# The fifth pass of every up product over 64 rows of the array

### Which function is being tuned?

```python
def _moe_ref(x, w_in, w_out):
    h = x @ w_in
    neg, pos = h <= -1.0, h >= 1.0
    g = np.where(pos, h, np.where(neg, 0.0, (h + 1.0) ** 2 / 4.0))
    return (g @ w_out).astype(np.float32)

def _moe2_ref(x, w_in, w_out):
    h = x @ w_in
    g = h - np.tanh(h)
    return (g @ w_out).astype(np.float32)

x = _attn_ref(x, weight_gen).reshape(8192, 192)
return _moe2_ref(_moe_ref(x, moe_w_in, moe_w_out), moe2_w_in, moe2_w_out)
```

### Which lines change?

The fifth of the five passes of an up product, low tail weights by the tail input, uses rows 0 to 63 of its weights and of its input, in place of all 128. There are 512 such products. It leaves out the product of the low weights with the low input (rows 64 to 127). The other four passes, the buffers and all waits stay as they are.

```diff
                 for k, (w, v) in enumerate(passes):
                     if c == 0 and m == FIRST and k in (2, 3):
                         pe.wait_ge(x_lo_ready, ph.s * 2 + k - 1)
-                    last = nc.tensor.matmul(bank[:, :], w[m][:, c * P:(c + 1) * P], v[m][b][:, :],
+                    rows = slice(0, TAIL) if k == 4 else slice(0, P)
+                    last = nc.tensor.matmul(bank[:, :], w[m][rows, c * P:(c + 1) * P], v[m][b][rows, :],
                                             start=k == 0, stop=k == 4)
                 last.then_inc(hidden_ready, 1)
```

### Where does the old version spend its time?

One profiled execution on the slowest core, in us unless ns is written; L12 is line 12 of the kernel. 1 busy time (PEld: TensorE's weight loads), 2 busy tenths in 40 slices (PEclk: granted clock), 3 DMA queues, 4 the chain that ended last, 5 costly groups with the idle time before them and its releaser, 6 DMA issues.

```text
span 1192.2 us, 15852 instructions
## 1 busy us (share of the span) xinstructions
PE 1181.7 (99%) x5262; PEld 977.6 (82%) x5262; DVE 1040.0 (87%) x1715; ACT 797.1 (67%) x1411; POOL 41.6 (3%) x42
## 2 busy tenths in 40 slices
PE   8999999999999999999999999999999999999998
PEld 7878788888888888888888888888888888888887
DVE  8999798998989889898998989989898898977765
ACT  5676667677666766667667666676667666677654
POOL 4431000000000000000000000000000000000000
PEclk9999999999999999999999999999999999999999
DMA  8310102011020110202001020110201101010001
GB/s 234 112 50 14 38 2 63 1 20 45 8 58 1 26 39 11 54 1 43 21 16 49 5 61 1 20 45 8 57 1 25 40 11 17 1 27 10 4 1 27
DMA packets 112422, 37.74 MB, mean 32 GB/s; under 512 B 101338, under 2 KB 107990, under 8 KB 112340
## 3 DMA queue, kind: packets, MB, share of 16 engines
q1 hardware_dynamic: 112196, 36.54, 12.9%
q10 hardware_dynamic: 144, 0.20, 0.0%
HBM read 24.89 MB, written 6.29 MB: 26 GB/s over the span
## 4 chain that ended last, share of the span: by engine, by line
PE 91%; DVE 6%; ACT 2%; issue 1%; DMA 0%; SPq 0%; DVEq 0%; ACTq 0%
PE hidden L452 45%; PE sum_tail L487 9%; PE sum_main L483 9%; PE sum_main L486 9%; PE sum_main L482 9%; PE sum_tail L484 9%; DVE act_lo L813 2%; DVE act_full L838 1%; DVE act_full L856 1%; ACT act_hi L624 1%; PE hidden L496 0%; DVE product L736 0%; DMA x_win<-in_x 0%; DVE curve L835 0%; ACT curve L636 0%
## 5 line engine op out<-in xcount | busy, mean ns | idle before, releaser
L624 ACT ACTIVATE act_hi<-act_full 128x512 fp32r<-128x512 f32 x496 | 313.1, 631 | 274.5 <-DVE act_full L838 218.9
L813 DVE TENSOR_TENSOR act_lo<-act_full,act_hi 128x512 fp32r<-128x512 f32 x496 | 340.8, 687 | 55.5 <-ACT act_hi L624 48.4
L838 DVE TENSOR_TENSOR act_full<-hidden,curve 128x512 f32<-128x512 f32 x256 | 174.6, 682 | 42.0 <-ACT curve L636 41.8
L452 PE MATMUL hidden<-in_hi,up_hi 128*128 128x512 f32 x512 | 200.5, 392 | 4.0 <-issue 1.7
L452 PE MATMUL hidden<-in_tail,up_tail_hi 128*128 128x512 f32 x512 | 199.6, 390 | 1.1 <-DVE in_tail L761 1.1
L452 PE MATMUL hidden<-in_lo,up_hi 128*128 128x512 f32 x512 | 199.3, 389 | 0.0
L452 PE MATMUL hidden<-in_hi,up_lo 128*128 128x512 f32 x512 | 199.2, 389 | 0.0
L452 PE MATMUL hidden<-in_tail,up_tail_lo 128*128 128x512 f32 x512 | 199.2, 389 | 0.0
L487 PE MATMUL sum_tail<-act_lo,down_tail 128*128 128x512 f32 x511 | 198.8, 389 | 0.0
L483 PE MATMUL sum_main<-act_hi,down_lo 128*128 128x512 f32 x511 | 198.8, 389 | 0.0
L486 PE MATMUL sum_main<-act_lo,down_hi 128*128 128x512 f32 x511 | 198.8, 389 | 0.0
(11 more groups left out here) (104 smaller groups left out, 1108.6 us busy)
## 6 DMA issues: line engine op xcount, KB each, us to landing
x_win<-in_x SPq DMA_DIRECT2D x14, 960.0 KB
out<-raw_up SPq DMA_DIRECT2D x360, 16.0 KB, 1.5
in_lo<-result SPq DMA_DIRECT2D x224, 16.0 KB, 1.8
raw_down<-in_moe_w_out SPq DMA_DIRECT2D x8, 384.0 KB, 4.7
raw_up<-in_moe_w_in SPq DMA_DIRECT2D x8, 256.0 KB, 3.3
raw_up_tail<-in_moe_w_in SPq DMA_DIRECT2D x16, 128.0 KB, 4.4
logits<-in_weight_gen SPq DMA_DIRECT2D x16, 112.0 KB, 2.1
end_main<-result SPq DMA_DIRECT2D x112, 16.0 KB, 1.8
```

Source lines behind the costliest of these rows:

```text
L452: last = nc.tensor.matmul(bank[:, :], w[m][:, c * P:(c + 1) * P], v[m][b][:, :], start=k == 0, stop=k == 4)
L624: nc.scalar.activation(act_hi[q % 4][:, :], ph.act(q)[:, :], ACT.Copy).then_inc(act_hi_ready, 1)
L813: nc.vector.tensor_tensor(act_lo[q % 4][:, :], ph.act(q)[:, :], act_hi[q % 4][:, :].bitcast(FP32), ALU.subtract).then_inc(act_lo_ready, 1)
L838: nc.vector.tensor_tensor(act_full[q % 2][:, :], h[:, :], c[:, :], ALU.subtract).then_inc(act_ready, 1)
```

### What were the times without the change?

| | |
|---|---|
| time, median of 3 | 1194.08 us (1194.04 to 1194.19) |
| the profiled execution's own time | 1194.04 us |
| span in its profile | 1192.2 us |
| TensorE matmul busy | 1181.7 us (99%) |
| weight loads busy | 977.6 us (82%) |
| VectorE busy | 1040.0 us (87%) |
| ScalarE busy | 797.1 us (67%) |
| matmuls | 5262 |
| granted TensorE clock | 1.00 |

### What did the forecast say?

The prediction took TensorE to bound the kernel almost throughout; 1024 shape changes at a likeliest 0.107 us each add 110 us to 1194 us, giving 1304 us, range 1192 to 1390 us.

### Did it help?

Run time went up by 16.6%.

| | before | after |
|---|---|---|
| time, median of 3 | 1194.08 us | 1392.68 us (1392.48 to 1393.13) |
| the profiled execution's own time | 1194.04 us | 1392.68 us |
| span in its profile | 1192.2 us | 1390.9 us |
| TensorE matmul busy | 1181.7 us | 1385.1 us |
| weight loads busy | 977.6 us | 935.5 us |

The ratio of after to before is 1.1662 (95% interval 1.1647 to 1.1678): the kernel is 198.6 us slower, with the same instructions, half the rows in a tenth of them, and the same clock.

What follows compares the result with a forecast made beforehand.

Steps and rivals of the forecast that it cites:

- The bound, and that nothing absorbs: Whole kernel: TensorE bounds it, 91% of the last-ending chain is its matmuls, and other engines already wait for it.
- Fewer rows bring nothing: Fifth up pass: 64 rows still stream 512 columns and load 128 columns of weights, so no gain was expected.
- The mechanism: Around each 64-row pass: two array shape changes per chunk, 1024 in all, might break the overlap of successive matmuls.
- the price of one change: At each change of array shape: likeliest 0.107 us on TensorE, giving 1194 + 110 = 1304 us.
- lost overlap: At each shape change: the matmul waits until the one before leaves the array, up to 0.162 us, together 166 us.
- a weight load that is no longer hidden: At each shape change: the load shows, 0.08 to 0.11 us as in matmuls after a wait, together 82 to 113 us.
- the sum of both terms at their largest: At each shape change: both costs at once, up to 0.27 us, 278 us over the kernel.
- Slower: Whole kernel: the changed kernel takes longer than the 1194 us before, by over 0.2%; chance 0.62.
- The rival: At shape changes: weights and matmuls of both shapes pipeline as now, starts 0.227 us apart, time 1194 us; chance 0.33.

### Why was the prediction wrong?

**The bound, and that nothing absorbs.** The prediction took TensorE for the bound, with no spare time to take up a longer period. This held: the period of a chunk, its ten matmuls of up and down product, grew from 2.267 to 2.667 us, 512 times 0.40 is 205 us, and 198.6 us arrived at the end. Something did absorb a little: TensorE's idle time fell from 10.5 to 5.8 us, nearly all of it in the first 200 us of the kernel.

**Fewer rows bring nothing.** This held. The kernel still issues 5262 matmuls, each streams its 512 columns, and a weight load of 64 rows took 183 ns against 188 ns for 128. Where narrow passes followed each other at full clock, their distances were the 0.23 us of wide ones. The Trainium skill, TensorE: Matmul & The Clock Gate, section LDWEIGHTS (loading the stationary operand), says that the time of a load goes by its columns and not by its rows; the 183 and 188 ns agree with that to 3%.

**The mechanism.** The prediction said that two changes of array shape per chunk, into 64 rows and back, would break the overlap of matmuls. This held in kind, and it is the main cause of the measured outcome: 1024 changes at 0.20 us each make the kernel 199 us slower. Runs that differ in the place of the narrow passes show it. With two 64-row passes side by side in each chunk (two changes) the kernel took 1405.6 us, and with one such pass (also two changes) 1392.7 us; with two of them, but a 128-row pass between (four changes), 1602.9 us. Two more changes per chunk cost 197 us and one more narrow pass 13 us. Each change thus costs about 0.20 us, while the second of two adjacent 64-row passes started 0.23 us behind the streaming of the first, like any other matmul. With 96 rows in the fifth pass, no such gap appears and the time was 1206 us: what costs 199 us is the 64-row shape next to the 128-row one, not an array that is partly unfilled. The Trainium skill, TensorEngine Tiling (Array Packing), section Tiling Modes, says that changing the tiling mode drains TensorE, and lists modes of 128, 64 and 32 rows, so that 96 is none of them. The runs agree in that a change between 64 and 128 rows costs time and 96 rows beside 128 show no such gap. How empty TensorE is when the next load begins they do not show, since the ends of its matmuls are modelled. Every run changed the rows of a pass's weights and of its input together, so which of the two the price hangs on is open.

**The step that failed: the price of one change.** The prediction had two terms, up to 0.162 us of lost overlap and 0.08 to 0.11 us of a weight load that is no longer hidden, and it set 0.107 us as a middle, as though one would occur or the other. The price measured was 0.20 us, nearly twice that, and by the timeline both terms occurred. The weights of the other shape are not loaded beside the running matmul: the load begins 0.317 us after that matmul's start, where the next matmul would have begun after 0.227, so 0.09 us are lost there, and then 0.11 us of load stand in the open, the size read from the matmuls behind waits. Together they are 0.20 us, and 1024 times that is 205 us and not 110. Of the lost overlap only 0.09 of 0.162 us was paid, since the load may start 0.07 us before the modelled end of the matmul before. The share of the two parts is read from the timeline, and no run tested them apart.

**The range.** It ended at 1390 us, 2.7 us short of 1392.7. The prediction itself named the sum of both terms at their largest, 278 us, which is 1472 us, and then closed the range well below it. A range that ends at 1390 us allows 0.19 us a change, and the measured 0.20 lay just beyond.

**The chances.** Slower at 0.62 was on the right side. The rival, that matmuls of both shapes pipeline and the time stays at 1194 us, had 0.33 and did not hold: 64-row passes kept the usual distance only behind other 64-row passes. With 96 rows in place of 64 it nearly held, at 1206 us.

### What carries over to other kernels?

Where TensorE is the bound, keep neighbouring matmuls in one row shape: a product over 64 rows is no cheaper than one over 128, and each change between the two cost 0.20 us here, nearly a whole matmul of 512 columns. Filling the other 64 rows, as the kernel before does with the tail's second part, is the better form; if narrow passes can't be avoided, put them side by side. That is shown for two in ten; with all ten matmuls of a chunk in 64 rows the clock fell to half and the kernel took 2221 us. When two costs can follow from one mechanism, add them unless a row shows that they exclude each other, and read the distances of starts, since the busy share stays near 100% in both kernels.

### What did the runs show that was not expected?

- A change of shape delays the matmul that the diff doesn't touch: the 128-row pass behind the 64-row one went from 389 to 495 ns, like the 64-row pass itself (498 ns).
- With every pass of the chunks in 64 rows, the granted clock fell from 1.00 (2.4 GHz) to 0.50 (1.2 GHz) at about 16.2 us and stayed there, though TensorE's records cover all of 500 to 600 us, for one; the kernel took 2221 us. Before it fell, they covered 2.36 of 2.60 us (13.6 to 16.2). With two 64-row passes apart in each chunk it was at 0.50 only from about 18 to 31 us, and with one pass, or two side by side, it stayed at 1.00. So a full busy share in the profile doesn't secure the clock. Each of these ran once, and why the clock fell is open.
- A 96-row fifth pass made the kernel 12 us slower than 128 rows, with starts of the 128-row passes behind it 0.23 to 0.24 us apart in place of 0.227, at a clock of 1.00; a second adjacent 64-row pass added 13 us, with distances of the same kind behind it. The cause is open.
